# Contexts of one set of heads and scores of the next in one run of matmuls, on alternating halves of the attention banks

### What does this kernel compute?

```python
# attention in windows: chunks of 32 queries see 8 memory keys and 56 keys around them
scores = scale * q_c @ k_full.T
a = exp(scores - max(scores)); a = a / (sum(a) + 1e-9)
out[chunk] = a @ v_full                  # q, k, v: (4, 8, 768, 64)
x = out as (3072 tokens, 512)
h = x @ w_in;  r = max(h, 0);  g = s * (r * r) + b;  x = g @ w_out      # d_ff 2048
h = x @ w_in2; g = h - tanh(h);                      x = g @ w_out2
```

### What was edited?

Within a pair of halves of each attention bank, a quad's scores and contexts now use one half and its transposes the other, and the halves swap from quad to quad. Contexts come two or three items later and transposes one (quads 0 to 2; in quad 3 they stay), so that the contexts of quad v and the scores of quad v + 1 follow one another in one run after items 13, 26 and 39. Only the first quad's scores still wait for the copied contexts on TensorE. ScalarE's copy of the contexts waits for the next scores, and VectorE's peak for the copy of the contexts before. Copies, loads of quads and one difference of x (x_sum) move with them.

```diff
 S_AFTER = {PERIOD * v: v for v in range(QUADS)}
-T_AFTER = {PERIOD * v + 9: v for v in range(QUADS)}
-C_AFTER = {PERIOD * v + 11: v for v in range(QUADS)}
+T_AFTER = {13 * v + 10 - v // 3: v for v in range(QUADS)}
+C_AFTER = {13 * v + 13 - v // 3 * 2: v for v in range(QUADS)}
...
-TURN_AT = {PERIOD * v + 10: v for v in range(QUADS)}
-COPY_AT = {PERIOD * v + 12: v for v in range(QUADS)}
-QUAD_LOAD_AT = {PERIOD * v + 13: v for v in range(QUADS)}
-X_SUM_ATTENDED = {27: (5,), 52: (6,), 53: (7,), 56: (4,)}
+TURN_AT = {13 * v + 11 - v // 3: v for v in range(QUADS)}
+COPY_AT = {13 * v + 14 - v // 3 * 2: v for v in range(QUADS)}
+QUAD_LOAD_AT = {PERIOD * v + 15: v for v in range(QUADS)}
+X_SUM_ATTENDED = {29: (5,), 52: (6,), 53: (7,), 56: (4,)}
...
+        def halves(A, v):
+            banks = attention_banks(A, v)
+            return (banks[:, :, 0:256], banks[:, :, 256:512])[::1 - 2 * (v % 2)]
...
         def scores_at(A, v):
-            return attention_banks(A, v)[:, :, 0:G * KEYS].rearrange("p h (u k) -> p h u k", u=G)
+            return halves(A, v)[0].rearrange("p h (u k) -> p h u k", u=G)
         def turned_at(A, v):
-            return attention_banks(A, v)[:, :, 2 * P:4 * P].rearrange("p b (u q) -> p b u q", u=2)
+            return halves(A, v)[1].rearrange("p b (u q) -> p b u q", u=2)
         def context_at(A, v):
-            return attention_banks(A, v)[:, :, 0:2 * P]
+            return halves(A, v)[0]
...
             def quad_scores(A, v):
-                if A > 0:
-                    pe.wait_ge(context_copied, QUADS * A + v)
+                if A > 0 and v == 0:
+                    pe.wait_ge(context_copied, QUADS * A)
...
+                        if at in C_AFTER:
+                            quad_context(A, C_AFTER[at])
                         if at in S_AFTER:
                             quad_scores(A, S_AFTER[at])
                         if at in T_AFTER:
                             quad_transpose(A, T_AFTER[at])
-                        if at in C_AFTER:
-                            quad_context(A, C_AFTER[at])
...
             def quad_copy(A, v):
                 act.wait_ge(context_ready, QUADS * A + v + 1)
+                if A > 0 and v + 1 < QUADS:
+                    act.wait_ge(scores_ready, QUADS * A + v + 2)
...
             def quad_peak(A, v):
                 dve.wait_ge(scores_ready, QUADS * A + v + 1)
+                if A > 0 and v > 0:
+                    dve.wait_ge(context_copied, QUADS * A + v)
```

### What did one profiled run look like?

The page is one execution under the profiler, slowest core; times in us unless marked ns, Lnnn a source line. Parts: engine busy times, 40 slices in busy tenths (PEclk is TensorE's granted clock), DMA queues, the critical chain, the costliest instruction groups (busy, mean ns, idle before and its releaser), DMA issues. The chain is left out here.

```text
span 1146.7 us, 23794 instructions
## 1 busy us (share of the span) xinstructions
PE 1101.9 (96%) x9504; PEld 976.8 (85%) x9504; DVE 766.0 (67%) x1440; ACT 499.4 (44%) x1225; POOL 115.3 (10%) x132
## 2 busy tenths in 40 slices
PE   5799999999998999999998999999997999999998
PEld 4688888888887999899987889998986899999997
DVE  5777676776777676667677666566576766676664
ACT  5555455555445434334345334344354434333332
POOL 1440000000034200000033300000014200000000
PEclk9899999999999999999998999999998999999999
DMA  9344344443032331131132310011022321321211
GB/s 313 142 167 162 122 161 130 155 145 136 39 116 73 143 111 38 74 111 43 68 129 74 129 74 38 38 74 38 37 92 74 129 74 38 111 82 37 104 66 46
DMA packets 32126, 112.74 MB, mean 98 GB/s; under 512 B 3472, under 2 KB 7696, under 8 KB 25104
## 3 DMA queue, kind: packets, MB, share of 16 engines
q1 hardware_dynamic: 31728, 111.16, 27.4%
q10 hardware_dynamic: 288, 0.07, 0.0%
HBM read 79.76 MB, written 31.46 MB: 97 GB/s over the span
## 5 line engine op out<-in xcount | busy, mean ns | idle before, releaser
L452 PE MATMUL h_ps<-x_hi,up_hi 128*128 128x256 f32 x1344 | 388.6, 289 | 20.9 <-ACT t_sb L598 10.1
L454 PE MATMUL h_ps<-x_hi,up_lo 128*128 128x256 f32 x1344 | 382.1, 284 | 0.0
L453 PE MATMUL h_ps<-x_lo,up_hi 128*128 128x256 f32 x1344 | 381.9, 284 | 0.0
L452 PEld LDWEIGHTS h_ps<-x_hi,up_hi 128*128 128x128 f32 x1344 | 257.7, 192 | 53.1 <-ACT t_sb L598 12.8
L453 PEld LDWEIGHTS h_ps<-x_lo,up_hi 128*128 128x128 f32 x1344 | 258.0, 192 | 16.6
L454 PEld LDWEIGHTS h_ps<-x_hi,up_lo 128*128 128x128 f32 x1344 | 257.7, 192 | 0.0
L471 PE MATMUL acc_ps<-g_hi,down_hi 128*128 128x512 f32 x384 | 154.0, 401 | 0.5 <-DVE g_lo L800 0.5
L472 PE MATMUL acc_ps<-g_lo,down_hi 128*128 128x512 f32 x384 | 152.5, 397 | 0.0
L475 PE MATMUL acc_ps<-down_hi,g_hi 128*128 128x512 f32 x384 | 151.8, 395 | 0.0
L476 PE MATMUL acc_ps<-down_lo,g_hi 128*128 128x512 f32 x384 | 151.8, 395 | 0.0
L473 PE MATMUL acc_ps<-g_hi,down_lo 128*128 128x512 f32 x384 | 150.5, 392 | 0.0
(11 more groups left out here) (95 smaller groups left out, 1624.5 us busy)
## 6 DMA issues: line engine op xcount, KB each, us to landing
qkv_sb<-qkv_in SPq DMA_DIRECT2D x80, 320.0 KB, 4.2
x_raw<-x_scratch SPq DMA_DIRECT2D x18, 1024.0 KB, 4.9
part_scratch<-y SPq DMA_DIRECT2D x12, 1024.0 KB, 3.8
y<-part_scratch SPq DMA_DIRECT2D x12, 1024.0 KB, 4.8
in_raw<-w_up_in SPq DMA_DIRECT2D x16, 512.0 KB, 3.6
out_raw<-w_down_in SPq DMA_DIRECT2D x16, 512.0 KB, 3.7
x_scratch<-x_raw SPq DMA_DIRECT2D x6, 1024.0 KB, 7.8
x_scratch<-y SPq DMA_DIRECT2D x6, 1024.0 KB, 3.9
```

The lines of the kernel that those rows point to most:

```text
L452: pe.matmul(h, wh, xh, start=(k == 0 and prod in OPENS), stop=False, skip_group_check=True)
L453: pe.matmul(h, wh, xl, start=False, stop=False, skip_group_check=True)
L454: mm = pe.matmul(h, wl, xh, start=False, stop=(k == 1), skip_group_check=True)
```

### How fast was the old version?

| What | Value |
|---|---|
| Time, median of 3 runs | 1148.98 us (1148.58 to 1149.12) |
| Profiled execution, its time and span | 1148.44 us, 1146.7 us |
| PE busy, share of the span | 1101.9 us, 96% |
| DVE, ACT, POOL busy | 766.0 (67%), 499.4 (44%), 115.3 us (10%) |
| PE busy in the windows 30 to 80, 80 to 130, 130 to 180, 180 to 230, 230 to 280 us | 41.78, 49.51, 49.52, 49.50, 49.49 of 50.00 us each |
| Contexts of the attended tiles A = 1 to 5 (L420, qkv_sb), in att_ps | start between 46.8 and 303.7 us |
| From one matmul's start to the next in an undisturbed train | 0.12 us (256 columns), 0.23 us (512 columns) |

### Faster or slower?

Change in run time: +0.22%.

The changed kernel took 1150.59 us (median of 14 runs, 1149.09 to 1152.66) against 1148.80 us before (14 runs, 1146.42 to 1149.83). The ratio is 1.0022, 95% interval 1.0015 to 1.0029: slower by 2.5 us (1.7 to 3.3, the interval times 1148.80), where about 3 us less had been forecast. The profiled execution took 1151.79 us, its span is 1150.0 us.

What follows compares the result with a forecast made beforehand. TensorE was taken to bound the kernel between 80 and 280 us. Savings of 2.9 and 2 us, less 1 for the first tile and 1 for the delay, gave about 3 us: 1146.0 us, between 1142.8 and 1149.8.

Steps and rivals of the forecast that it cites:

- an exit and an entry: On TensorE, at 15 joins of contexts with the next scores: each saves 0.19 us, together 2.9 us.
- the contexts' wait for the copied transposes: On TensorE before context runs: a third item in between removes some 10 waits of 0.2 us over 20 quads, 2 us.
- The run from which the prediction read the wait: A context run on TensorE starting 0.29 us more than a step late, 0.20 of it waiting for VectorE's copy.
- the price of the delay: Loss on TensorE from later exponentials: 0.1 to 0.2 us for each tight snapshot, charged as 1 us.
- the delay itself: On ScalarE and VectorE: the contexts' copy before the peak search makes exponentials and everything queued behind about 0.8 us later.
- the snapshot of the first product, behind one to three exponentials: On ScalarE: it becomes tight in two of the four quads, 0.1 to 0.2 us each, 1 us in all.
- The strongest way to be slower that was named: Exponentials hold the snapshot back, stalling TensorE 0.8 us at 15 joins: 12 us lost, some 1157 us; slower by over 0.2%: 0.17.
- The 1 us taken off because TensorE still waits for weights in the first tile: In the first tile TensorE waits for weights, so savings there do not reach the end: 1 us less gain.

### Why was the prediction wrong?

- The main cause: the change made ScalarE's copy of a quad's contexts (0.60 us; a quad is one of the four parts of a tile's attention) a step between TensorE's scores of the next quad and VectorE's search for their peak. The exponentials came 0.75 us later, and with them what stands behind them in ScalarE's order, above all the relu of the second product of a duet (a duet is one of the four parts of a tile's feed-forward work), which in the second quad stands behind all four pairs of exponentials. TensorE's next product in that bank waits for the relu: it lost 0.88 us there instead of 0.24 in the tile that was followed (first scores at 150.17 us), and 0.90 to 0.91 instead of 0.40 to 0.41 in the other three tiles between 80 and 300 us. With the copy moved behind the exponentials, and the joined runs kept, the kernel took 1143.68 us, 4.5 us less than before; with the late copy alone and no joined runs it took 1154.24 us, 5.5 us more. With the copy as in the change, and only the relu put ahead of the last two pairs and the normalisation later by as much, it took 1145.24 us, 2.8 us less than before.
- That an exit and an entry, the time lost between large and small matmuls, are saved wherever contexts and the next scores join in one run, 0.19 us at each of 15 joins, was right: after the change contexts and scores follow one another without a gap, and between two kernels that differ in the joins and the places of transposes, their copies and contexts alone, a tile took 0.77 to 0.86 us less. 0.57 of this is three joins, most of the rest the wait of the first quad's contexts.
- That the contexts' wait for the copied transposes goes in some 10 of 20 quads was half right: 8 such waits between 80 and 300 us became 4. The first quad's went. In the first three quads the contexts now stand three items behind the transposes, but in the fourth quad two as before, and the wait of 0.2 us stayed there. The run from which the prediction read the wait was itself that of a fourth quad. The term was 1 us and not 2.
- The step that failed is the price of the delay: 1 us was charged, and the delay without the joins cost 5.5 us. The prediction had the delay itself right (0.8 us against 0.75 measured), but looked for its harm only at "the snapshot of the first product, behind one to three exponentials" (ScalarE's copy of a duet's first product, for which TensorE also waits), at 0.1 to 0.2 us in each of two quads of a tile. That much it did cost: waits for the snapshot, with the way out behind them, took 0.17 to 0.24 us in the fourth quads, and in the second quads of three of four tiles. The relu behind the fourth pair of exponentials was put at nothing, and there the loss grew by 0.5 to 0.64 us a tile, the largest part. The kernel before already waited there, in each of the four tiles, 2.5 us in all by TensorE's weight loads; a wait that is already there has no slack. In the tile that was followed the relu came 0.65 us later and TensorE lost 0.64 us more at it; in the other three it came 0.75 us later, and TensorE lost 0.5 us more at it and 0.23 at a snapshot wait just ahead.
- The strongest way to be slower that was named, a full 0.8 us at each of 15 joins and 1157 us, was of the right kind, but too large and placed at the snapshot: one join of three a tile met a relu without slack. The sum over the tile from 150 us on goes: saved 0.57 and 0.20; lost 0.64 at the relu, about 0.33 around the fourth quad's transposes (a snapshot wait of 0.09 with 0.10 behind it, 0.08 and 0.06 at the transposes), and 0.20 as that quad's contexts waited here and not before. The difference is 0.40; the tile took 0.42 us more.
- What stays open: from the first scores run on to the last contexts, the five attended tiles took 1.58 us more in the profiles (0.33, 0.29, 0.42, 0.28 and 0.26), and the whole kernel 2.5 us, with an interval that begins at 1.7. The profiled execution also began its first attended tile 1.1 us later than before (32.56 against 31.48 us), but three of the experiments' kernels share the changed kernel's start and began theirs at 30.72, 31.50 and 31.51 us, so nothing shows that the change has a part in that. The 1 us taken off because TensorE still waits for weights in the first tile was not seen either: that tile took 0.33 us more, much like the others.
- That peak and copy wait for each other is not arbitrary. The Trainium skill, PSUM — Partial Sum Buffer, section "PSUM bank collisions raise a hardware error", says that two engines must not touch one bank in the same 32-partition quadrant at once, even where both only read, and even at different columns. No run here shows it, and a peak that reads beside the copy was not tried; what was run reorders the two.
- The relu began right behind the last exponential, at 168.63 us, though its input was over by about 166.98. The Trainium skill, PSUM — Partial Sum Buffer, says in the section "Engine vs sequencer instructions" that ScalarE's queue is strictly first in, first out. The trace agrees.

### What carries over to other kernels?

When a change moves work of a second engine ahead of something, follow that engine's own order to the first instruction behind it that the bottleneck waits for, and look whether the profile already shows a wait there: one that exists has no slack, and here it took the whole delay of what it waited for (0.64 of 0.65 us). Saving entries on the bottleneck and delaying its supplier are two separate terms; here 0.8 us a tile were saved and 1.1 to 1.3 lost, and putting the delayed copy behind the urgent work kept the saving without the loss. When halves of a bank are shared, decide which user is urgent before choosing which waits for which.

### What did the runs show of the hardware?

Two runs of small matmuls in tiles of different shapes (contexts in 64*64, then scores in 64*32) follow each other on TensorE with no loss that shows: scores start 1.07 us behind the contexts' start, and a large matmul behind the contexts started 1.06 to 1.07 us after it. What is paid is the way in from large matmuls (0.09 to 0.10 us) and the way out to them (0.10 to 0.12 us), once a run and not once a shape.
